# Three-stage transformer block in fp32r on one core: start addresses of the buffers that TensorE reads

## Chip, cores and metric

One Trainium2 chip, one core. The metric is the device time of one execution in microseconds; lower is better. Before the change three runs took 1192.39, 1195.64 and 1197.21 us, median 1195.64.

## What is computed

Three things in a row, all in fp32:

```python
# attention: 4 batches, 8 heads, 768 positions, head size 64
for c in range(24):                      # chunks of 32 queries
    k_full = [8 memory keys, keys c*32-16 ... c*32+40]
    out[:, :, chunk] = softmax(0.125 * q_c @ k_full.T) @ v_full
x = out as (3072, 512)

# mixture of experts: 8 experts, the best 2 for each token
noisy = x @ w_gate + log1p(exp(x @ w_noise)) * noise
top2, weights = two best of noisy, softmax over the two
x = sum over the two: weight * (relu(x @ w1[e]) @ w2[e])     # 512 -> 1024 -> 512

# dense stage
h = maximum(x @ u1, x @ u2, x @ u3)                           # 512 -> 768
result = h @ u_out                                            # 768 -> 512
```

## The kernel before

All engines run programs written out by hand, joined by semaphores. The work goes through the stages in turn.

**Attention** runs over 24 tiles of 128 tokens; its matmuls are short (moving rows of 64, 65 or 128 columns). Each tile's rows go to DRAM (`x_rows`), the gate's product is summed in PSUM. **Routing** on DVE then makes, for each of 55 tiles of 128 expert rows, the list of its tokens (`tokidx`), its expert, and a plan of when the pieces of the next expert's weights are due (`pieces_i`, `free_i`).

**Experts.** For each tile t, POOL gathers 128 rows of `x_rows`, SP transposes them by DMA, DVE joins the two 16-bit planes (`x_join`), ACT rounds to fp32r (`xTH`), and DVE takes the rest (`xT_low`, line 957, `xTL`). TensorE runs `up(t + 2)` and `down(t)` alternately (L1201 and L1219). Every product is made of three fp32r matmuls in the helper `mm3` (L1195 to L1199): high x high, high x low, low x high. In `up` the 128 x 128 blocks of `xTH` and `xTL` are the weights that are loaded, and rows of 512 columns of `wH` or `wL` move: 24 matmuls into `H_ps`. DVE and ACT copy `H_ps` out (L963, L623), SP transposes it by DMA, and DVE and ACT make `hTH` and `hTL`. `down` loads these as weights and moves 512 columns of `wH` or `wL`: 24 matmuls into `Y_ps`. `up` of the next tile waits for the `xTL` of its tile and for `H_ps` to be copied out.

The expert weights lie in two rings, `wH` and `wL`, with 16384 columns each (two experts). A piece is two chunks of 1024 columns: a DMA into `raw`, ACT's rounding into `wH` (L667), POOL's subtraction into `wL` (L464), and POOL's DMA of the chunk after next (L468). ACT does its part in `high_due(t)`, in program order between its copies for the tiles, and waits there for the transfer. After the eighth expert the dense stage's weights take the same way into slot 0 of the ring.

**Dense stage.** Six groups of 512 tokens. POOL gathers each token's two expert rows, DVE weighs and adds them, TensorE transposes them against `ident`, ACT and DVE make `x2TH` and `x2TL` (two buffers each, one per parity of the group). `three` (L1282) loads 128-column blocks of the dense weights `UH`, `UL` (in the rings) and moves 512 columns of `x2TH` or `x2TL` into `A_ps`; the first two column blocks of the first group are done in two halves of 256 columns. DVE takes the maximum of three, ACT and DVE split it into `h2H` and `h2L`. `down2` (L1319) loads 128-column blocks of `h2H` and `h2L` and moves 512 columns of `UOH` or `UOL` (in the rings) into `C_ps` and `X2_ps`. For even groups `h2H` and `h2L` are the buffers `h2H0` and `h2L0`, for odd ones the unused columns of the rings behind the dense weights (`last_stage`, L185).

**Memory.** `sb` takes the next free bytes of every partition, each buffer at a multiple of 32 bytes, in the order of the source. A scope that is closed gives its bytes back, so the stages' buffers lie over each other. The first buffer of the program starts at byte 16512 of the partition. Before the change `wH` and `wL` (65536 bytes each) come first, then `raw` (2 x 4096), `ident` (512), `wg` (256), `hm` (2 x 2048), the small tables, and then the buffers of the stage. A row of 512 columns has 2048 bytes, a block of 128 columns 512.

Of the kernel before, what the change touches and what calls it, by code (L numbers as in the profile page):

```python
# [6 lines left out]
F32 = mybir.dt.float32  # L7
BF16 = mybir.dt.bfloat16
F16 = mybir.dt.float16
F32R = mybir.dt.float32r  # L10
I32 = mybir.dt.int32
# [6 lines left out]
P = 128  # L18
# [14 lines left out]
U = N // P  # L33
DK = D // P
NE, F, TOPK = 8, 1024, 2
FK = F // P
T = TOPK * U + NE - 1
# [3 lines left out]
F2K = F2 // P  # L41
GT = 4
# [6 lines left out]
W2 = 3 * DK * F2 + F2K * D  # L49
RING = NSLOT * W  # L50
# [10 lines left out]
def build(nc, qT, kW, vW, wgn, noise, weights, out):  # L61
# [3 lines left out]
    with ExitStack() as ctx:  # L65
# [3 lines left out]
        def sb(name, shape, dt=F32, scope=ctx):  # L69
            return scope.enter_context(nc.sbuf_tensor(name, shape, dt))  # L70
# [3 lines left out]

        sc = ExitStack()
        sb("under_high_slot_0", [P, W], F32, sc)
        kB = [sb(f"kB{i}", [P, HP, KL], F32, sc) for i in range(2)]
# [6 lines left out]
        sc = ExitStack()  # L86
# [6 lines left out]
        wH = sb("wH", [P, RING], F32R)  # L93
        wL = sb("wL", [P, RING], F32R)
        raw = [sb(f"raw{i}", [P, CH]) for i in range(2)]
        ident = sb("ident", [P, P])
        wg = sb("wg", [P, DK, 2 * NE])

        hm = [sb(f"hm{i}", [P, GT * P]) for i in range(2)]
        noise_s = hm[0][:, 0:NE * U].rearrange("p (e u) -> p e u", e=NE)  # L100
        rev8 = hm[0][:, NE * U:2 * NE * U].rearrange("p (e u) -> p e u", e=NE)
        iota_t = hm[0][:, 2 * NE * U:2 * NE * U + T + 2]
        seg = hm[1][:, 0:NE * U].rearrange("p (e u) -> p e u", e=NE)
        upto = sb("upto", [P, P], BF16)
        ones = sb("ones", [P, P], BF16)
        slot_i = sb("slot_i", [P, TOPK, U], I32)
        wt = sb("wt", [P, TOPK, U])
        tokidx = sb("tokidx", [P, T], I32)
        wofs_i = sb("wofs_i", [P, T], I32)
        wwait_i = sb("wwait_i", [P, T], I32)  # L110
        ntiles_i = sb("ntiles_i", [P, 1], I32)
# [5 lines left out]
        small = hm[1][:, 192:256].rearrange("p (r e) -> p r e", e=NE)  # L117
        small_i = hm[1][:, 256:272].bitcast(I32).rearrange("p (r e) -> p r e", e=NE)
        pairs_i = hm[1][:, 272:276].bitcast(I32).rearrange("p (r e) -> p r e", e=2)


        sc = ExitStack()
# [15 lines left out]
        sc = ExitStack()  # L138
# [16 lines left out]
        sc = ExitStack()  # L155
# [4 lines left out]
        hTp = sb("hTp", [P, 2 * FK, P], U16, sc)  # L160
        hc = sb("hc", [P, FK, P], F32, sc)
        ys = [sb(f"ys{i}", [P, D], F32, sc) for i in range(2)]
        ix = [sb(f"ix{i}", [P, 1], I32, sc) for i in range(2)]

        g_more = [sb(f"g_more{i}", [P, D], F32, sc) for i in range(4)]
        hTH = [sb(f"hTH{i}", [P, FK, P], F32R, sc) for i in range(2)]
# [5 lines left out]
        sc = ExitStack()  # L172
# [1 line left out]
        x2TH = [sb(f"x2TH{i}", [P, DK, GT * P], F32R, sc) for i in range(2)]  # L174
        x2TL = [sb(f"x2TL{i}", [P, DK, GT * P], F32R, sc) for i in range(2)]
        h2H0 = sb("h2H0", [P, F2K, GT * P], F32R, sc)
        h2L0 = sb("h2L0", [P, F2K, GT * P], F32R, sc)
        gb = [sb(f"gb{i}", [P, D], F32, sc) for i in range(2)]
        iy = [sb(f"iy{i}", [P, TOPK], I32, sc) for i in range(2)]
        sc.close()  # L180

        ga_first = [ga[0][:], ga[1][:], g_more[0][:], g_more[1][:]]
# [2 lines left out]
        def last_stage(w):  # L185
            return (w[:, 0:3 * DK * F2].rearrange("p (w k f) -> p w k f", w=3, k=DK),
                    w[:, 3 * DK * F2:W2].rearrange("p (k n) -> p k n", k=F2K),
                    w[:, W2:W2 + F2K * GT * P].rearrange("p (k n) -> p k n", k=F2K))

        UH, UOH, h2H1 = last_stage(wH)  # L190
        UL, UOL, h2L1 = last_stage(wL)
        h2H, h2L = [h2H0[:], h2H1], [h2L0[:], h2L1]

        os_ = [r[:, 0:D] for r in raw]

# [1 line left out]
        sc = ExitStack()  # L197
# [7 lines left out]
        sc = ExitStack()  # L205
# [4 lines left out]
        sc = ExitStack()  # L210
# [556 lines left out]
        def _(dve):  # L767
# [271 lines left out]

            def h2_low(g, f, j):  # L1040
                dve.wait_ge(h2H_ready, F2K * g + f + 1)
                dve.tensor_tensor(h2L[j][:, f], hm[f % 2][:], h2H[j][:, f].bitcast(F32),
                                  ALU.subtract).then_inc(h2L_ready, 1)

            def group(g, j, last=False):

                for f in range(F2K):
                    if not last and f < GT:
                        combine(GT * (g + 1) + f, g_landed[f % 2], 32 * ((GT // 2) * g + f // 2 + 2),
                                ga[f % 2][:], gb[f % 2][:])  # L1050
                    maxes(g, f)
                    if not last and 1 <= f <= GT:
                        x2T_low(g + 1, f - 1, 1 - j)
                    h2_low(g, f, j)
# [35 lines left out]
        def _(pe):  # L1090
# [96 lines left out]
            for m in range(TOPK * U):  # L1187
                if m % (TOPK * U // QT) == 0:
                    pe.wait_ge(r_onehot, m // (TOPK * U // QT) + 1)
                last = mm(G_ps[:, 0:T], onehot_r[:, :, m], onehot_t[:, :, m],  # L1190
                          start=(m == 0), stop=(m == TOPK * U - 1))
# [3 lines left out]
            def mm3(out_, xH, xL, wH_, wL_, first, last):  # L1195

                mm(out_, xH, wH_, start=first, stop=False)  # L1197
                mm(out_, xH, wL_, start=False, stop=False)  # L1198
                return mm(out_, xL, wH_, start=False, stop=last)  # L1199
# [119 lines left out]
            def down2(g, j, first=False, tokens=None):  # L1319

                pe.wait_ge(h2L_ready, F2K * (g + 1))
                pe.wait_ge(x2TL_ready, tokens)
                for n in range(GT):
                    if not (first and n < 2):
                        pe.wait_ge(o_ready, GT * g + n - 1)
                    to = C_ps[:] if n % 2 == 0 else X2_ps[:].rearrange("p k c -> p (k c)")
                    for f in range(F2K):
                        col = slice(n * P, (n + 1) * P)
                        last = mm3(to, h2H[j][:, f, col], h2L[j][:, f, col], UOH[:, f, :], UOL[:, f, :],
                                   f == 0, f == F2K - 1)  # L1330
                    last.then_inc(c_done, 1)

# [2 lines left out]
            up2(1, 1, second=True)  # L1335
            pe.wait_ge(w_split, NCH)
            down2(0, 0, True, 3 * GT)
            with pe.Fori(0, (NG - 4) // 2) as i:
                for j in range(2):
                    g = 2 * i + 2 + j  # L1340
                    up2(g, j)
                    down2(g - 1, 1 - j, tokens=GT * (g + 2))
            up2(NG - 2, 0)
            down2(NG - 3, 1, tokens=GT * NG)
            up2(NG - 1, 1, last_=True)
            down2(NG - 2, 0, tokens=GT * NG)
# [56 lines left out]
```

## Time and profile before

| | |
|---|---|
| runs | 1192.39, 1195.64, 1197.21 us |
| profiled execution | 1196.69 us; span of its instructions 1195.1 us |
| mean granted TensorE clock | 0.98 |
| PE busy | 1142.5 us, 96% of the span |
| DVE, ACT, POOL busy | 593.4, 379.1, 412.2 us |
| DMA | 165.71 MB, mean 139 GB/s |

The page's busy time of PE counts matmuls that overlap once; the mean length of one matmul includes its way through the array and is longer than the distance from one start to the next. Views of the timeline give each instruction's start and length, in order of start; a granted clock of 1.0 is 2.4 GHz.

### The profile page before, as it was taken

To read this page: it belongs to the slowest core of one execution; us is meant where nothing else is said; L and a number is where in the kernel's file an instruction comes from. 1 tells how busy PE (TensorE), PEld (TensorE's weight loads), DVE (VectorE), ACT (ScalarE), POOL (GpSimd) and SP (SyncE) were. 2 spreads that over 40 slices of the span, in tenths; PEclk is the share of its full clock that TensorE was granted. 3 is DMA by queue.
4 is the path that set the end of the run, shared out by engine and by line. 5 is a ranking of instruction groups with operands and counts; after the bars stand their busy time and mean duration, and the time that the engine had idled before them with its cause. 6 is when DMAs were issued, how large, how long until landed. Compare 5 with 4: busy or idle time off the path is not lost.

```text
span 1195.1 us, 22142 instructions
## 1 busy us (share of the span) xinstructions
PE 1142.5 (96%) x6683; PEld 954.0 (80%) x6684; DVE 593.4 (50%) x685; ACT 379.1 (32%) x511; POOL 412.2 (34%) x397
## 2 busy tenths in 40 slices
PE   7997869999999999999999998599999999999998
PEld 6996858888888888888888887488888888888887
DVE  5777747566474654755657453443532313132120
ACT  3666024434343442433434332212111112111111
POOL 4441155536364372653637435322110202010000
PEclk9999789999999999999999999699999999999999
DMA  9885267968788586776878769531111101110001
GB/s 349 325 302 202 71 157 204 229 119 209 164 209 183 142 203 158 165 199 139 193 173 200 186 140 152 150 89 53 53 50 39 53 36 53 53 36 18 18 9 62
DMA packets 215956, 165.71 MB, mean 139 GB/s; under 512 B 178048, under 2 KB 179712, under 8 KB 215872
## 3 DMA queue, kind: packets, MB, share of 16 engines
q1 hardware_dynamic: 190192, 86.56, 30.3%
q0 software_dynamic: 18032, 62.66, 19.5%
q10 hardware_dynamic: 7680, 15.73, 3.6%
q8 instruction: 40, 0.66, 0.2%
q14 instruction: 12, 0.10, 0.0%
HBM read 95.19 MB, written 28.31 MB: 103 GB/s over the span
## 4 chain that ended last, share of the span: by engine, by line
PE 79%; DMA 3%; issue 2%; POOL 2%; DVE 1%; ACT 1%; POOLq 0%; ACTq 0%; SPq 0%; DVEq 0%
PE A_ps L1197 8%; PE A_ps L1198 8%; PE A_ps L1199 8%; PE H_ps L1197 8%; PE Y_ps L1197 7%; PE H_ps L1198 7%; PE Y_ps L1198 7%; PE Y_ps L1199 7%; PE H_ps L1199 7%; DMA raw<-weights 1%; PE C_ps L1199 1%; PE X_ps L1199 1%; PE C_ps L1198 1%; PE X_ps L1198 1%; PE C_ps L1197 1%
## 5 line engine op out<-in xcount | busy, mean ns | idle before, releaser
L464 POOL TENSOR_TENSOR wL<-raw,wH 128x1024 f32 (+1 forms) x68 | 174.7, 2570 | 129.0 <-ACT wH L667 124.4
L1197 PE MATMUL H_ps<-wH,xTH 128*128 (+1 forms) x424 | 169.2, 399 | 9.2 <-DVE hp L963 5.4
L1197 PE MATMUL A_ps<-x2TH,wH 128*128 128x512 f32 (+1 forms) x456 | 176.4, 387 | 1.4 <-DVE x2TL L1028 1.4
L969 DVE COPY hc<-hTp 128x2048 uint16<-128x2048 uint16 x55 | 107.1, 1948 | 136.9 <-DMA hTp<-hp 136.8
L1199 PE MATMUL A_ps<-x2TH,wL 128*128 128x512 f32 (+1 forms) x456 | 174.4, 382 | 0.0
L1198 PE MATMUL A_ps<-x2TL,wH 128*128 128x512 f32 (+1 forms) x456 | 174.4, 382 | 0.0
L1198 PE MATMUL H_ps<-wL,xTH 128*128 (+1 forms) x424 | 168.5, 397 | 0.0
L1197 PE MATMUL Y_ps<-wH,hTH 128*128 x424 | 166.4, 393 | 1.7 <-DVE hTL L974 1.7
L1199 PE MATMUL H_ps<-wH,xTL 128*128 (+1 forms) x424 | 166.4, 393 | 0.0
L1198 PE MATMUL Y_ps<-wL,hTH 128*128 x424 | 166.0, 391 | 0.0
L1199 PE MATMUL Y_ps<-wH,hTL 128*128 x424 | 165.9, 391 | 0.0
L1036 DVE TENSOR_TENSOR hm<-hm,A_ps 128x512 f32<-128x512 f32 x36 | 24.7, 687 | 206.8 <-ACT hm L726 206.7
L963 DVE COPY hp<-H_ps 128x1024 uint16<-128x1024 uint16 x55 | 67.2, 1221 | 104.4 <-PE H_ps L1199 104.4
L1197 PEld LDWEIGHTS H_ps<-wH,xTH 128*128 128x128 f32 x424 | 80.6, 190 | 31.4 <-issue 13.3
L1197 PEld LDWEIGHTS A_ps<-x2TH,wH 128*128 128x128 f32 x456 | 85.6, 188 | 19.6 <-DVE x2TL L1028 1.6
L1199 PEld LDWEIGHTS A_ps<-x2TH,wL 128*128 128x128 f32 x456 | 85.6, 188 | 18.7
L1198 PEld LDWEIGHTS A_ps<-x2TL,wH 128*128 128x128 f32 x456 | 85.6, 188 | 17.6
L623 ACT COPY hp<-H_ps 128x1024 uint16<-128x1024 uint16 x54 | 54.7, 1012 | 139.0 <-PE H_ps L1199 98.0
L1197 PEld LDWEIGHTS Y_ps<-wH,hTH 128*128 128x128 f32 x424 | 80.3, 189 | 19.0 <-issue 2.1
L1199 PEld LDWEIGHTS H_ps<-wH,xTL 128*128 128x128 f32 x424 | 80.6, 190 | 18.2
L1199 PEld LDWEIGHTS Y_ps<-wH,hTL 128*128 128x128 f32 x424 | 80.2, 189 | 16.9
L1198 PEld LDWEIGHTS Y_ps<-wL,hTH 128*128 128x128 f32 x424 | 80.3, 189 | 16.7
(188 smaller groups left out, 1641.5 us busy)
## 6 DMA issues: line engine op xcount, KB each, us to landing
raw<-weights POOLq DMA_DIRECT2D x68, 512.0 KB, 4.5
y_rows<-ys ACTq DMA_DIRECT2D x53, 256.0 KB, 2.8
vS<-vW SPq DMA_DIRECT2D x24, 520.0 KB, 5.9
qs<-qT SPq DMA_DIRECT2D x24, 256.0 KB, 4.6
x_rows<-xp SPq DMA_DIRECT2D x24, 256.0 KB, 3.9
out<-raw SPq DMA_DIRECT2D x24, 256.0 KB, 2.0
kB<-kW SPq DMA_DIRECT2D x6, 892.0 KB, 8.6
raw<-weights SPq DMA_DIRECT2D x8, 512.0 KB, 3.8
```

The costliest lines, as they stand in the source:

```text
L464: pool.tensor_tensor(wL[:, bass.ds(at, CH)], raw[j][:], wH[:, bass.ds(at, CH)].bitcast(F32), ALU.subtract).then_inc(w_split, 1)
L623: act.copy(hp3[:, :, 0:F // 2], H_bits[:, :, 0:F // 2]).then_inc(h_first, 1)
L963: dve.tensor_copy(hp3[:, :, F // 2:F], H_bits[:, :, F // 2:F]).then_inc(h_second, 1)
L969: dve.tensor_copy(hc[:].bitcast(U16).rearrange("p k (c two) -> p two k c", two=2), hTp[:].rearrange("p (two k) c -> p two k c", two=2)).th ...
L1036: dve.tensor_tensor(hm[f % 2][:], hm[f % 2][:], a[:, 1], ALU.max).then_inc(max_ab, 1)
L1197: mm(out_, xH, wH_, start=first, stop=False)
L1198: mm(out_, xH, wL_, start=False, stop=False)
L1199: return mm(out_, xL, wH_, start=False, stop=last)
```

## The change

Seven small buffers (`ident`, `wg`, `upto`, `ones`, `slot_i`, `wt`, `tokidx`) and a filler are allocated ahead of everything, and a second filler stands ahead of the stages' buffers. `ix` and `iy` leave their stages' scopes for the permanent part. `h2L0` loses its last two rows, which now lie in the last 1024 columns of `wL`; `h2L` becomes a function that finds the row. No instruction is added, removed or moved.

```diff
+        ident = sb("ident", [P, P])
+        wg = sb("wg", [P, DK, 2 * NE])
+        upto = sb("upto", [P, P], BF16)
+        ones = sb("ones", [P, P], BF16)
+        slot_i = sb("slot_i", [P, TOPK, U], I32)
+        wt = sb("wt", [P, TOPK, U])
+        tokidx = sb("tokidx", [P, T], I32)
+        sb("to_row_9", [P, 8])
...
         raw = [sb(f"raw{i}", [P, CH]) for i in range(2)]
-        ident = sb("ident", [P, P])
-        wg = sb("wg", [P, DK, 2 * NE])
...
-        upto = sb("upto", [P, P], BF16)
-        ones = sb("ones", [P, P], BF16)
-        slot_i = sb("slot_i", [P, TOPK, U], I32)
-        wt = sb("wt", [P, TOPK, U])
-        tokidx = sb("tokidx", [P, T], I32)
...
+        ix = [sb(f"ix{i}", [P, 1], I32) for i in range(2)]
+        iy = [sb(f"iy{i}", [P, TOPK], I32) for i in range(2)]
+        sb("to_row_80", [P, 8])
...
-        ix = [sb(f"ix{i}", [P, 1], I32, sc) for i in range(2)]
...
-        h2L0 = sb("h2L0", [P, F2K, GT * P], F32R, sc)
+        h2L0 = sb("h2L0", [P, F2K - 2, GT * P], F32R, sc)
         gb = [sb(f"gb{i}", [P, D], F32, sc) for i in range(2)]
-        iy = [sb(f"iy{i}", [P, TOPK], I32, sc) for i in range(2)]
...
-        h2H, h2L = [h2H0[:], h2H1], [h2L0[:], h2L1]
+        h2H = [h2H0[:], h2H1]
+        h2L0_end = wL[:, W2 + F2K * GT * P:RING].rearrange("p (k n) -> p k n", k=2)
+
+        def h2L(j, f):
+            if j == 0:
+                return h2L0[:, f] if f < F2K - 2 else h2L0_end[:, f - F2K + 2]
+            return h2L1[:, f]
...
-                dve.tensor_tensor(h2L[j][:, f], hm[f % 2][:], h2H[j][:, f].bitcast(F32),
+                dve.tensor_tensor(h2L(j, f), hm[f % 2][:], h2H[j][:, f].bitcast(F32),
...
-                        last = mm3(to, h2H[j][:, f, col], h2L[j][:, f, col], UOH[:, f, :], UOL[:, f, :],
+                        last = mm3(to, h2H[j][:, f, col], h2L(j, f)[:, col], UOH[:, f, :], UOL[:, f, :],
```

## Rows read from the trace of the kernel before

**Rows 1.** The page, part 1: busy us, share of the span, instructions.

```profile
PE 1142.5 (96%) x6683; PEld 954.0 (80%) x6684; DVE 593.4 (50%) x685; ACT 379.1 (32%) x511; POOL 412.2 (34%) x397
```

**Rows 2.** Windows: stretch, length, each engine's busy us (instructions), granted clock, DMA.

```profile
176.00:265.00 89.00, 89.00 (x382) 72.72 (x383) 54.77 (x40) 34.47 (x41) 41.78 (x33) 0.98 0.81 187
265.00:698.00 433.00, 433.00 (x1897) 355.31 (x1896) 259.55 (x198) 170.87 (x205) 221.38 (x175) 1.00 0.76 178
698.00:743.00 45.00, 45.00 (x199) 36.65 (x197) 22.56 (x19) 17.21 (x21) 26.01 (x18) 1.00 0.78 156
...
790.00:1193.00 403.00, 401.62 (x1808) 326.82 (x1808) 115.94 (x175) 67.34 (x116) 46.31 (x56) 1.00 0.13 42
```

**Rows 3.** Timeline of PE, one tile of up and down: start, length, instruction.

```profile
495.99 0.39 PE L1197 MATMUL H_ps<-wH,xTH 128*128 x1
...
501.48 0.39 PE L1197 MATMUL Y_ps<-wH,hTH 128*128 x1
...
506.92 0.39 PE L1197 MATMUL H_ps<-wH,xTH 128*128 x1
```

**Rows 4.** Timeline of PE in the dense stage, 18 matmuls apart.

```profile
999.72 0.39 PE L1197 MATMUL A_ps<-x2TH,wH 128*128 128x512 f32 x1
...
1003.92 0.39 PE L1197 MATMUL A_ps<-x2TH,wH 128*128 128x512 f32 x1
```

**Rows 5.** Timeline of PE, output products: even group, odd group; each 18 matmuls apart.

```profile
898.23 0.39 PE L1197 MATMUL X_ps<-wH,h2H 128*128 128x512 f32 x1
...
902.35 0.39 PE L1197 MATMUL A_ps<-x2TH,wH 128*128 128x512 f32 x1
...
1099.82 0.39 PE L1197 MATMUL C_ps<-wH 128*128 128x512 f32 x1
...
1103.90 0.39 PE L1197 MATMUL X_ps<-wH 128*128 128x512 f32 x1
```

**Rows 6.** PE at half clock, 9 apart; transposes of ident: cold, warm, length of one.

```profile
755.48 0.63 PE L1197 MATMUL Y_ps<-wH,hTH 128*128 x1
...
759.32 0.62 PE L1197 MATMUL Y_ps<-wH,hTH 128*128 x1
...
121.75 2.55 PE L1096 MATMUL T_ps<-ident 128*128 128x128 f32 x11
...
L1096 PE MATMUL T_ps<-ident x11: 417/417/417, 121.8 to 123.9; 128*128 128x128 f32 x11
...
144.77 2.46 PE L1096 MATMUL W_ps<-ident 128*128 128x128 f32 x21
...
L1096 PE MATMUL W_ps<-ident x67: 272/273/273, 144.8 to 152.0; 128*128 128x128 f32 x67
```

**Rows 7.** Timeline of DVE and PE: xTL at an expert's first piece, and an ordinary one.

```profile
262.58 2.88 DVE L957 TENSOR_TENSOR xTL<-xc,xTH 128x512 fp32r<-128x512 f32 x1
...
265.60 0.49 PE L1197 MATMUL H_ps<-wH,xTH 128*128 x1
...
503.95 0.69 DVE L957 TENSOR_TENSOR xTL<-xc,xTH 128x512 fp32r<-128x512 f32 x1
```

**Rows 8.** Experts' end: ACT's last copy, PE's wait, chain's transfer, median transfer.

```profile
748.45 1.04 ACT L667 CAST wH<-raw 128x1024 f32 x1 [10.43 <-DMA raw<-weights]
...
PE H_ps L1239 <- ACT hp L623: 8.4, 1, 8.4
...
734.64 13.63 DMA raw<-weights
...
raw<-weights POOLq DMA_DIRECT2D x56, 512.0 KB, 4.5
```

**Rows 9.** One group by form in the dense stage: busy us, mean ns, idle before.

```profile
L1197 PE MATMUL A_ps<-x2TH,wH 128*128 128x512 f32 x408 | 162.8, 399 | 0.0
```

**Rows 10.** Timeline of PE, half-width products, 26 apart.

```profile
785.00 0.28 PE L1197 MATMUL A_ps<-x2TH,wH 128*128 128x256 f32 x1
...
787.95 0.28 PE L1199 MATMUL A_ps<-x2TH,wL 128*128 128x256 f32 x1
```

## The prediction

> **What bounds the kernel now.** I read the page's busy shares first, then busy time by stage, and last the start times of single matmuls on the timeline. PE is busy for nearly the whole span [rows 1]. By stage, PE has no idle time from 176 to 743 us (the experts) and next to none from 790 us to the end (the dense stage) [rows 2]. So in these two stages the time is the number of matmuls times the distance between two of their starts; nothing else enters while PE stays the last to finish. The "mean ns" of a group (395) is no use for this: matmuls overlap, so I divide stretches of the timeline by the number of starts in them.
>
> The reader should see four distances, all for the same instruction (128 columns of weights, a moving row of 512 fp32r values, that is 2048 bytes), all at a granted clock of 1.0:
> - H_ps 228.8 ns (5.49 us for 24) and Y_ps 226.7 ns (5.44 us for 24) [rows 3];
> - A_ps 233.3 ns (4.20 us for 18) [rows 4];
> - the output product with h2H0/h2L0 as weights 228.9 ns (4.12 us for 18), with the copy that lies in the weight ring 226.7 ns (4.08 us for 18) [rows 5].
>
> At a granted clock of 0.5 (1.2 GHz) the distance is 3.84 us for 9, or 426.7 ns, exactly 512 columns at 1.2 GHz [rows 6]. Half of that is 213.3 ns. So at 2.4 GHz between 13 and 20 ns per matmul are not the array's work. They appear only when the array could take data at the full rate, so I read them as time in which an operand comes too slowly. The transposes of ident read a row of only 512 bytes: 21 of them span 2.46 us and one lasts 0.273, so the distance is 109.4 ns; 11 cold ones span 2.55 us with 0.417 for one, so 213.3 ns, half of which is 106.7 [rows 6]. Their excess at full clock is 2.7 ns. That gives my floor for a 512-column matmul whose operands arrive in time: 213.3 + 2.7 = 216.0 ns.
>
> The Trainium skill ("TensorE: Matmul & The Clock Gate", section "Back-to-back issue gap") gives N/2.4 + 2.5 ns for a warm matmul, 215.8 ns here, which the 109.4 ns of the transposes agrees with and the 226.7 to 233.3 ns of the large products do not.
>
> **Where the operands lie.** The allocator's first byte is 16512 of the partition, 128 above a multiple of 2048. Adding up the declared sizes in steps of 32 bytes gives, as the remainder by 2048: wH, wL, ident 128; xTH, xTL, x2TH, x2TL, h2H0, h2L0 1856; hTH, hTL 1920. So the moving row begins at 128 in H, Y and the output products, and at 1856 in A; the weights begin at 1856 plus a multiple of 512 in H and in the output products of even groups. Sorted by this, the distances fall into order: a moving row at 1856 costs 6.6 ns over one at 128 (A against Y), weights at 1856 cost about 2.2 ns over those at 1920 or 128 (H against Y, the two halves of [rows 5]). The position of an operand matters, then, and no large product here has its moving row on a multiple of 2048: every one runs over such a multiple.
>
> **The change, part by part.** No engine instruction, DMA or wait is added or removed; every queue keeps its order. The seven small buffers moved to the front take 1888 bytes and the filler 32; 16512 + 1920 = 18432 = 9 x 2048. The second filler does the same ahead of the stage buffers. By the same addition, every operand of the 512-column products then begins at 0, the weights at multiples of 512.
>
> *Experts (176 to 698 us).* 382 + 1897 = 2279 matmuls [rows 2], half at 228.8 and half at 226.7, mean 227.7. The trace has no aligned case, so the new distance is bounded by 216.0 below and by the worst distance in the trace, 233.3, above. I take 216.0, because the rows point that way: the excess shrinks as position improves, and it is gone for the short reads of ident. 2279 x 11.7 ns = 26.7 us. Part of it doesn't arrive. At the first weight piece of an expert, DVE's xTL takes 2.88 us instead of 0.69, beside POOL's subtraction, and PE starts H_ps 0.14 us behind it [rows 7]. I find seven such tiles, and three more right after 176 us. xTL's chain starts when H_ps ends, so at these ten the 24 matmuls of Y_ps beneath it (24 x 10.7 ns = 0.26 us) are gained and waited for again: 2.6 us. On the other tiles xTL ends at 504.64 for a start at 506.92 [rows 3, 7], 2.3 us of slack of which 0.26 goes. Left: 24.1 us.
>
> *The experts' end (698 to 763 us).* ACT, which also moves H_ps out, waits there for the last weight pieces; its last copy starts at 748.45 after 10.43 us of waiting, and PE waits 8.4 us for ACT [rows 8]. Four pieces pass through DMA, ACT and POOL at their own pace. A faster PE only arrives earlier, so the 199 matmuls of the stretch [rows 2] lose their 199 x 11.7 ns = 2.3 us and I count nothing; the matmuls after the wait are at the low clock, where [rows 6] show no excess. One weight transfer there takes 13.63 us where the median is 4.5 [rows 8]: if it falls otherwise, up to 9 us come back. That bound goes into the range, not the sum.
>
> *Dense stage.* A_ps has three groups of 408, one for each line of mm3 [rows 9]: 1224 x (233.3 - 216.0) = 21.2 us. The output products are 6 groups x 4 token tiles x 6 rows x 3 = 432 by the loops, half with h2H0/h2L0: 216 x 12.9 ns + 216 x 10.7 ns = 5.1 us. The 144 half-width ones stand at 2.95 us for 26, 113.5 ns [rows 10]; against 109.4 that is at most 0.6 us. ACT and DVE are busy for 67 and 116 us of 403 [rows 2], so they follow. The two rows of h2L0 in the end of wL are written by the same DVE instructions; the last reader of those bytes before is the last expert's Y_ps, long done. Nothing.
>
> *Attention, gate, routing (0 to 176 us).* These matmuls are short and their pace is set by transfers and by DVE; I cost the new positions there at nothing.
>
> **The sum.** 24.1 + 21.2 + 5.1 + 0.6 = 51.0 us. The profiled execution took 1196.69 us (span 1195.1 and 1.6 around it), so it would take 1145.7. The median of the runs is 1.05 lower: **1144.6 us**.
>
> **Rivals.**
> *Only a small granule counts.* The positions 128 and 1920 are multiples of 128, 1856 only of 64. If being on a multiple of 128 is all that helps, then Y_ps is already at its best and everything ends at 226.7. For it: Y_ps and the ring half of [rows 5] agree to the tenth with weights at 1920 and at 128; and half-width products keep 113.5 ns, 4 above the transposes, though their moving rows run from 832 to 1856 in one half and from 1856 in the other, so crossing a multiple of 2048 shows nothing there. Against: the transposes' 2.7 ns. Gain: A 1224 x 6.6 = 8.1, H 1140 x 2.1 = 2.4, output 216 x 2.2 = 0.5; 11.0 us, **1184.6 us**.
> *Half the excess goes*, say to 221 ns: 3935 matmuls x 5 ns = 19.7 us less gained, **1164 us**.
> *Nothing.* What I sort by position could go by role (which tile moves, which is loaded); then A, H and Y keep their distances: **1195.6 us**. The Trainium skill ("SBUF — State Buffer", "Specifications (TRN2)") has cachelines of 16 bytes, each crossing to a new line paying; by that rule all of 128, 1856, 1920 and 0 are equally good and this is the outcome.
> *Slower.* After the change the weights and the moving row always begin at equal remainders by 512. That weights' position costs 2.2 ns shows that the two reads touch each other. If equal positions collide, every product goes to the worst distance in the trace, 233.3: 2279 x 5.6 + 432 x 5.5 ns = +15.2 us, **1210.8 us**. It decides as soon as the common distance is over 229.5 ns, today's mean over the 3935. Against it: the ring half of [rows 5] has both operands at 128 and is among the fastest.
>
> **How the numbers follow.** Forecast (216.0) 0.50; about half the excess 0.10; small granule 0.20; nothing 0.13; slower 0.07. About 0.5%, 6 us, is what can be told from no change. The first three are faster (0.80), the fourth the same, the fifth slower. The range takes in the first three: from 1144.6 less the 9 us of the late transfer, 1135, to 1184.6 and some 3 us of spread, 1188.
>
> **What would show it.** Right: 24 starts of Y_ps in about 5.18 us, 18 of A_ps in 3.89, PE idle at the experts' end longer by some 2 us, the late xTL unchanged in length, the dense stage near 376 us for 403. Wrong: Y_ps still at 226.7 with A_ps down to it (small granule); all four distances as before (nothing); Y_ps up to 229.5 or more (collision); or distances of 216 with new PE waits for xTL or hTL on most tiles, in which case the 2.3 us of slack was misread.

## Result, and the profile after

The changed kernel takes 1180.63 us (median of 6 runs, 1177.89 to 1186.8) against 1194.95 before; ratio 0.9879, interval 0.9855 to 0.9904. It is faster, by 1.2%, but by 14 us and not by the 51 forecast. The profiled execution took 1181.95 us, span 1180.4.

The timeline of PE answers [rows 3] and [rows 4]: one tile of the experts, then A_ps (start, length, instruction):

```profile
496.48 0.39 PE L1206 MATMUL H_ps<-wH,xTH 128*128 x1
...
501.92 0.39 PE L1206 MATMUL Y_ps<-wH,hTH 128*128 x1
...
997.54 0.39 PE L1206 MATMUL A_ps<-x2TH,wH 128*128 128x512 f32 x1
...
1001.62 0.39 PE L1206 MATMUL A_ps<-x2TH,wH 128*128 128x512 f32 x1
```

H_ps: 5.44 us for 24, or 226.7 ns (228.8 before). A_ps: 4.08 us for 18, or 226.7 ns (233.3). Y_ps and the output products are at 226.7 too. Everything has come down to the distance that Y_ps had before, and nothing below it. The half-width products are slower: over all 144 of them the mean distance is 119.8 ns against 114.7 before (113.5 in the stretch of [rows 10]).

The stages by the windows of PE's activity (length, busy us of PE, PEld, DVE, ACT, POOL, clock, DMA share, GB/s):

```profile
265.00:698.00 433.00, 433.00 (x1906) 357.02 (x1905) 257.32 (x198) 171.38 (x206) 222.49 (x176) 1.00 0.71 179
698.00:743.00 45.00, 44.54 (x197) 36.21 (x195) 24.22 (x21) 18.13 (x22) 26.72 (x19) 1.00 0.71 165
...
790.00:1178.00 388.00, 386.98 (x1751) 320.22 (x1749) 113.28 (x170) 66.26 (x115) 44.29 (x54) 1.00 0.13 42
```

The experts' 433 us hold 1906 matmuls for 1897 [rows 2]: nine more, 2 us. And the busy share of the DMA engines is 0.71 for 0.76, at nearly the same GB/s. That was in no step of the prediction.

To see where 14.7 us of span went, the same instructions can be followed in both traces. The stretch from the last matmul of the last H_ps to the first of A_ps has these ends, first before, then after:

```profile
731.71 0.39 PE L1199 MATMUL H_ps<-wH,xTL 128*128 x1
...
779.21 0.36 PE L1197 MATMUL A_ps<-x2TH,wH 128*128 128x256 f32 x1
```

```profile
731.02 0.39 PE L1208 MATMUL H_ps<-wH,xTL 128*128 x1
...
771.71 0.36 PE L1206 MATMUL A_ps<-x2TH,wH 128*128 128x256 f32 x1
```

47.5 us became 40.7. The account, in us, after less before: up to the start of the third H_ps +0.5; from there to the last H_ps -1.2; this stretch -6.8; half-width products +0.7; the rest of A_ps and the products between -7.4; last output products -0.5. So TensorE's products gave some 8 us, and the experts' end, where the products set nothing, nearly as much. ACT's last weight copy there, against [rows 8]:

```profile
741.59 1.05 ACT L676 CAST wH<-raw 128x1024 f32 x1 [4.39 <-DMA raw<-weights]
```

It starts 10.6 us behind the last matmul of H_ps, where it was 16.7 before; that is some 6 of the 6.8 us.

### The profile page after: what moved, and what is told of

The parts are those of the page before. It is cut to its first block, busy times and chain, and to the rows that moved or that the text cites. A ratio compares the mean times of both kernels' runs of the same rounds, so it can differ in the third digit from the quotient of the medians.

```text
span 1180.4 us, 22142 instructions
## 1 busy us (share of the span) xinstructions
PE 1133.9 (96%) x6683; PEld 956.3 (81%) x6684; DVE 585.2 (50%) x685; ACT 378.8 (32%) x511; POOL 410.4 (35%) x397
## 4 chain that ended last, share of the span: by engine, by line
PE 82%; DMA 2%; issue 1%; DVE 1%; POOL 1%; ACT 0%; ACTq 0%; POOLq 0%; SPq 0%; DVEq 0%
PE A_ps L1206 8%; PE A_ps L1208 8%; PE A_ps L1207 8%; PE H_ps L1206 8%; PE Y_ps L1206 8%; PE Y_ps L1208 8%; PE Y_ps L1207 8%; PE H_ps L1207 8%; PE H_ps L1208 8%; DMA hTp<-hp 2%; PE C_ps L1206 1%; PE X_ps L1206 1%; PE C_ps L1207 1%; PE X_ps L1207 1%; PE X_ps L1208 1%; PE C_ps L1208 1%
## 5 line engine op out<-in xcount | busy, mean ns | idle before, releaser
L978 DVE COPY hc<-hTp 128x2048 uint16<-128x2048 uint16 x55 | 109.6, 1994 | 129.1 <-DMA hTp<-hp 129.1
L1207 PEld LDWEIGHTS H_ps<-wL,xTH 128*128 128x128 f32 x424 | 80.8, 190 | 16.6
```

Source lines behind the costliest of these rows:

```text
L978: dve.tensor_copy(hc[:].bitcast(U16).rearrange("p k (c two) -> p two k c", two=2), hTp[:].rearrange("p (two k) c -> p two k c", two=2)).th ...
```

## Experiments

The remainders below are starts of buffers above a multiple of 2048. Kernels called "none of the computation" write zeros and run only matmuls on constant operands, 36 for each case; the distance is taken over the last 23.

**1. A grid of starts.** None of the computation; in a loop over remainders:

```diff
+ for m in (0, 32, 64, 96, 128, 192, 256, 512, 1024, 1856):     # moving row
+     for s in (the same):                                     # weights
+         36 x matmul(A, st[s ...: 128 columns], mv[m ...: 512 columns])
```

> A kernel that does none of the computation (its output is zeros): runs of 36 fp32r matmuls, 128 weight columns and 512 moving columns each, for each of 10 x 10 starting remainders of moving row and weights (0, 32, 64, 96, 128, 192, 256, 512, 1024, 1856 bytes above a multiple of 2048). Small absolute granule of 128 (theory A): 226.7 ns wherever both remainders are multiples of 128, 229 with only the weights off, 233 with only the moving row off, and worst with both off. Relative position (theory B): 226.7 on the whole diagonal, whatever the common remainder, 64 included. Floor of 216 somewhere (theory C, what is left of the prediction): at least one pair of remainders gives 216 to 218 ns. If none does, 13 ns over 213.3 belong to the fp32r matmul itself.

Distances in ns (a line is a start of the moving row, a column a start of the weights):

```
row \ weights  0     32    64    96    128   192   256   512   1024  1856
0            226.7 233.4 233.4 234.1 232.7 229.0 226.7 226.7 226.6 233.4
64           228.9 233.3 226.7 233.4 233.4 232.1 228.7 228.7 228.7 226.7
128          232.8 233.4 228.8 233.3 226.7 233.4 232.2 232.1 232.3 228.9
1856         229.1 233.3 226.7 233.4 233.5 232.2 228.8 228.8 228.8 226.7
```

(The six rows left out follow the same rule: those for 256, 512 and 1024 repeat that for 0.) The diagonal is 226.7 throughout, 64 included; 0, 256, 512 and 1024 are alike; and only the difference counts, modulo 256: weights 64 further cost 6.7 ns, 192 further 2.3, 128 further 6.0. This is theory B, the one of the relative position. It gives the distances of the kernel before to within 0.3 ns: H_ps weights 192 further (229), A_ps weights 64 further (233.3), Y_ps equal modulo 256. Theory A, with multiples of 128, falls: 128 further costs 6 ns. So does the floor: of 100 pairs none is under 226.6.

**2. Only ix moved.** The smallest edit that makes all differences zero:

```diff
-        ix = [sb(f"ix{i}", [P, 1], I32, sc) for i in range(2)]
...
         m_s = sb("m_s", [P, 8, U])
+        ix = [sb(f"ix{i}", [P, 1], I32) for i in range(2)]
```

> The kernel before, with only the two index buffers ix moved to the permanent part, so that the stages' buffers begin at 1920 above a multiple of 2048 and hTH, hTL stay at 1920; wH and wL stay at 128. Theory A (granule 128): all products at 226.7 ns and a time of 1180 to 1184 us, ratio 0.988, the same as the full change. Rival (multiples of 2048, or of 256 or more, matter): A_ps stays above 228 ns and less than half of the 14 us comes.

1185.27 us, ratio 0.9916 (0.9889 to 0.9943). In the trace all products of 512 columns are at 226.7 ns. So one line gives the whole TensorE part. But it lay 4 to 5 us above the full change.

**3. Stages' buffers 64 further, rings at 0.** In the changed kernel:

```diff
-        sb("to_row_80", [P, 8])
+        sb("to_row_80", [P, 24])
```

> The changed kernel with the stages' buffers 64 bytes further, the rings still at 0. Theories A and B: H_ps back to 229 ns, A_ps back to 233, Y_ps now off as well (its weights are at 64) and at 229; so 1195 us or a little more. If the gain came from the rings or from ident instead, the distances stay at 226.7.

1207.02 us, one run. The same kernel in ten runs:

> Stage buffers 64 bytes further than in the changed kernel. Theory B2: 8 to 12 us slower than the kernel before, because H_ps, Y_ps and the even output products are at 233.4 (weights minus row = 64) and A_ps at 229 (192).

1200.98 us, ratio 1.0045 (1.0016 to 1.0075): slower than before, by 6 us and not by the 8 to 12 expected. In its timeline the 24 of H_ps take 5.60 us, 233.3 ns:

```profile
516.15 0.39 PE L1206 MATMUL H_ps<-wH,xTH 128*128 x1
...
521.75 0.39 PE L1206 MATMUL Y_ps<-wH,hTH 128*128 x1
```

The positions can cost 20 us against the changed kernel, with not one instruction different. (Not all of it is TensorE's: the buffers of the stages that DMA reads and writes lie at 64 here too, see experiments 5 and 6.) The first expectation named 229 for H_ps, from the sign of the difference in the kernel before; by the grid it must be 233.4, which the second expectation said and the trace shows.

**4. Everything 64 further, rings too.**

```diff
-        sb("to_row_9", [P, 8])
+        sb("to_row_9", [P, 24])
```

> The changed kernel with everything behind the small buffers 64 bytes further, rings too: moving rows and weights all begin at 64 above a multiple of 2048. Theory B (relative position): 226.7 ns everywhere and about 1181 us. Theory A (absolute granule): A_ps and H_ps both at 233 or more, 1200 us or more.

1186.3 us, ratio 0.9933 (0.9905 to 0.9961); all products at 226.7. For the distances it is the relative position, but the time is again some 5 us above the full change, and not the 1181 us expected.

**5. Is that second distance real?** The full change and the one-line edit on one chip:

> The changed kernel as it is, on the same chip as the next two. About 1181 us, ratio 0.988.

> The kernel before with only ix moved, beside the full change on one chip. Theory B2: equal to the full change within 3 us, since all products stand at 226.7 in both. Rival: multiples of 2048 give something else beside (transfers, copies), then the full change is 4 us or more ahead, as the medians of two separate sessions suggest (1180.6 and 1185.3).

1180.03 us (0.9869, 0.9829 to 0.9908) and 1188.04 us (0.9933, 0.9906 to 0.996). Eight apart with equal products: theory B alone doesn't hold the whole gain. The traffic view of the two profiles, from 265 to 698 us, has the queue of the transposes (packets, MB, share of 16 engines' time), first before, then after, then the one-line edit:

```profile
q1 hardware_dynamic: 123741, 31.03, 39.2%
```

```profile
q1 hardware_dynamic: 125001, 31.36, 34.3%
```

```profile
q1 hardware_dynamic: 123837, 31.07, 41.4%
```

0.392 x 433 us x 16 / 123741 is 21.9 ns for a packet; after, 19.0; with ix alone moved, 23.2. Nearly all these packets have about 256 bytes (31.03 MB / 123741 is 251). In the full change the large buffers that DMA reads and writes in the experts and the dense stage begin at multiples of 256; before, most were at 64 modulo 256 (`raw` and `xTp` at 128), with ix moved they are at 128. The Trainium skill ("DMA: Bandwidth & Descriptors", "How a descriptor splits into AXI transactions") says that, by the vendor's account, a transaction covers at most 256 bytes and starts at a 256-byte boundary, so that a 256-byte descriptor that starts elsewhere takes two. The packet times agree in direction; that the packets are split so is not seen in a trace.

**6. The two parts taken apart.** Four kernels on one chip: the full change; the same 256 further (`to_row_9` of 72 columns); 128 further (40 columns); and the DMA part alone, the changed kernel with

```diff
-        sb("to_row_9", [P, 8])
+        sb("to_row_9", [P, 8 + 16])
-        sb("under_high_slot_0", [P, W], F32, sc)
+        sb("under_high_slot_0", [P, W + 48], F32, sc)
         wL = sb("wL", [P, RING], F32R)
+        sb("behind_rings", [P, 48])
...
+        sb("before_hT", [P, 16], F32, sc)
         hTH = ...; hTL = ...
+        sb("behind_hT", [P, 48], F32, sc)
```

> The changed kernel as it is, on the same chip as the next three: 1180 us, ratio 0.987 to 0.988, 256-byte packets of the transposes at 19 to 20 ns on average.

> The changed kernel 256 bytes further, so that every large buffer begins at 256 above a multiple of 2048. Theory (two parts: weights and moving row equal modulo 256 for TensorE; buffers that DMA reads and writes at multiples of 256): same as the full change within 3 us, 226.7 ns, packets at 19 to 20 ns. Rival, multiples of 2048 matter: 4 us or more slower than the full change.

> The changed kernel 128 bytes further, every large buffer at 128 above a multiple of 2048. Two-part theory: 226.7 ns everywhere, but packets back at 22 to 23 ns, and the time of the run with only ix moved, 1185 to 1188 us, 4 to 8 us above the full change. If the distance between the full change and the run with only ix moved was chance, it equals the full change within 3 us.

> TensorE's operands keep the distances modulo 256 that they have in the kernel before (rings at 64, hTH and hTL at 64, the others at 0), and only the buffers that DMA reads and writes come to multiples of 256. Two-part theory: H_ps 229, A_ps 233, Y_ps 226.7 as before, packets at 19 to 20 ns, and 1187 to 1191 us: 4 to 8 us under the kernel before. If DMA positions are worth nothing: 1194 to 1196 us.

| | products | DMA buffers mod 256 | us | ratio to before (interval) |
|---|---|---|---|---|
| full change | 226.7 | 0 | 1180.78 | 0.9881 (0.9844 to 0.9919) |
| 256 further | 226.7 | 0 | 1180.17 | 0.9857 (0.9821 to 0.9893) |
| 128 further | 226.7 | 128 | 1185.59 | 0.9896 (0.9861 to 0.9931) |
| DMA part alone | as before | 0 | 1189.78 | 0.9956 (0.9932 to 0.998) |

The DMA part alone gives 5 us, its interval clear of 1. Its products are the old ones (H_ps 5.49 us for 24 in its timeline, as in [rows 3]), and from the first matmul of A_ps to the last of the kernel it takes 412.0 us, where before it was 412.1 and in the full change 404.9:

```profile
507.86 0.39 PE L1209 MATMUL H_ps<-wH,xTH 128*128 x1
...
513.35 0.39 PE L1209 MATMUL Y_ps<-wH,hTH 128*128 x1
```

and its transposes are at 19.3 ns a packet, those of the kernel 128 further at 23.6; in the traffic views from 265 to 698 us:

```profile
q1 hardware_dynamic: 124238, 31.16, 34.7%
```

```profile
q1 hardware_dynamic: 125440, 31.47, 42.8%
```

256 is enough; 2048 shows nothing more for either part. The engines' own instructions do not explain the 5 us: POOL's subtraction of a chunk has a median of 2.43 us before, 2.42 in the full change and 2.43 with the DMA part alone, ACT's rounding 1.05 in all three. The intervals of the first three rows overlap, so the 5 us between 0 and the other remainders rest less on that pair than on four medians with equal products that lie at 1185.27 to 1188.04 us (experiments 2, 4, 5 and the third row here), against four at 1180.03 to 1180.78 with DMA's buffers at multiples of 256. The place is the experts' end: from the last H_ps to the first A_ps the five profiles with DMA buffers at multiples of 256 take 38.7 to 41.0 us (40.7, 38.7, 41.0, 40.6, 39.9), the seven without 41.9 to 47.5 (47.5, 46.2, 47.2, 46.3, 42.2, 41.9, 46.4). Twice it came out nearly as short without them, so this is a tendency of a stretch that lives on transfers, not a fixed sum. Nor does it hang on the last weight copy alone: in the profile of the kernel 128 further that copy starts 11.4 us behind the last H_ps, nearly as early as in the full change, and the stretch still takes 46.4. One transpose takes long there:

```profile
735.77 10.94 DMA hTp<-hp
```

**7. Why 226.7 and not 216?** None of the computation; finer differences, fewer weight columns, shorter rows, bf16:

> Again none of the computation, only runs of 36 matmuls. Theory B2: what counts is the start of the weights minus the start of the moving row, modulo 256 bytes, because the load of the next weights is read while the row moves; the rest at equal starts, 13.3 ns over 213.3, is the same meeting at its least. Then (1) fine distances of 4 to 252 bytes lie between 226.7 and 234.1 and none is lower; (2) loading fewer weight columns (96, 64, 32) at equal starts brings the distance down in proportion, from 226.7 towards 216; (3) bf16 operands, which read half the bytes, stand at 216 whatever the shift. Theory D: the 13.3 ns belong to a moving row of 4-byte values alone: (2) stays at 226.7 with fewer weight columns. Theory C2 (a low spot was missed): one of the fine distances gives under 220 ns, and the kernel could have it. For shorter rows (448 to 128 columns) B2 expects the same absolute excess as long as the row lasts longer than the load, so a larger share.

```
weights further by   4     8    16    48   112   176   208   240   252
                   232.4 230.7 233.3 233.3 233.3 229.7 233.3 228.3 226.7
columns moved        512    448    384    320    256    192    128
equal starts        226.7  202.7  173.3  146.7  120.0  111.7  111.6
weights 64 further  233.4  202.3  174.8  146.7  117.8  111.6  111.6
weights 192 further 228.7  199.9  173.3  146.7  117.8  111.7  111.5
weight columns     128    96    64    32                      (equal starts)
                  226.7  230.0 229.7 231.7
bf16, weights 0, 32, 64 or 128 further, or 64 ahead: 215.8
```

No difference is below 226.7, so theory C2 is out. Loading fewer weight columns does not help, so theory B2's price for the 13 ns at equal starts is out too. At equal starts an fp32r matmul of 256, 320, 384 or 512 columns costs its columns plus 13.3 ns, one of 448 columns 16.0. B2 expected the price of unequal starts to stay with shorter rows. It does not: with 320 columns or fewer none of the eight shifts costs anything, with 448 a shift of 192 is faster than equal starts, and with 256 equal starts are the slowest of the eight (117.3 to 119.8 for the others). So equal starts are a rule for 512 columns, worth up to 3 ns at 384, and none below.

bf16 stands at 215.8 whatever the shift, as expected, 2.5 over its columns, as the formula that the Trainium skill ("TensorE: Matmul & The Clock Gate", section "Back-to-back issue gap") gives for an isolated warm matmul has it. Here the matmuls' starts have to be read with care: four of the 180 records are missing, and 24 distances counted as 23 look like 225.2 ns. The weight loads are complete:

```profile
L73 PE MATMUL A<-mvb,stb 128*128 128x512 bf16 x176 | 38.6, 379 | 0.2
...
545.97 38.53 PEld L73 LDWEIGHTS A<-mvb,stb 128*128 128x128 bf16 x180 [0.27 <-issue]
```

The first two loads start 15 ns apart and the last takes 0.10 us; what is left, 38.42 us for 178 distances, is 215.8 ns over all five cases.

Then the row read from fewer bytes, the same block over and over:

> None of the computation, runs of 36 fp32r matmuls, 128 weight columns and 512 moving columns, at equal starts and with the weights 64 bytes further. The moving row or the weights are read from fewer bytes: the same element again and again, or a block of 8, 16, 64, 256 or 512 bytes repeated. Theory B2 (two reads meet): with the weights taken from one element the distance falls to 216 at both shifts, and the shift of 64 costs nothing any more; the same with the moving row from one element. Theory D (the 13.3 ns over 213.3 belong to a row of 4-byte values as such): all stay at 226.7 or more at equal starts.

```
block of the row    whole row   4, 8 or 16 B   64 B   256 B   512 B   weights from one element
equal starts        226.7        215.8       242.0  226.7   226.7          231.3
weights 64 further  233.4        215.8       242.2  233.3   233.3          231.7
```

In the timeline, the whole row (5.22 us between two starts 23 apart) and the row of one element (4.97):

```profile
32.02 0.84 PE L86 MATMUL A<-mv,st 128*128 128x512 f32 x3
...
37.24 0.84 PE L86 MATMUL A<-mv,st 128*128 128x512 f32 x3
...
40.07 0.81 PE L86 MATMUL A<-mv,st 128*128 128x512 f32 x3
...
45.04 0.81 PE L86 MATMUL A<-mv,st 128*128 128x512 f32 x3
```

The floor of 216 is there for fp32r, but in these cases only when the row comes from 16 bytes or fewer. With the weights from one element B2 expected 216 too, and it is 231.3: the 13 ns at equal starts are not shown to be a meeting of the two reads. The price of the shift does vanish when either side is read from one element (row: 215.8 at both starts; weights: 231.7 against 231.3), so that part needs both reads. Last, other orders of reading the row, and as little as one weight column:

> None of the computation, runs of 36 fp32r matmuls. First the moving row in other orders (blocks of 32, 64, 128 bytes repeated; then whole rows read in 16- to 256-byte blocks that jump by 64 to 1024 bytes), at equal starts and with the weights 64 bytes further; then the plain row with 1, 4, 8, 16, 32 and 64 weight columns. If the row's read alone, in the order of its bytes, is what lasts 13 ns too long, then the number of weight columns changes nothing down to 1, and some order may reach 216. If it is the meeting with the weights' read, 1 to 8 weight columns give 216 to 218 ns and the orders change little. Blocks of 64 bytes repeated were at 242; blocks of 32 should be worse or equal, blocks of 128 between 226.7 and 242.

32 bytes repeated: 216.7; 64: 241.4; 128: 236.5. Whole rows in blocks that jump: 226.7 to 276.1 at equal starts, none better than the plain order. One weight column: 231.3; four 231.3, eight 226.7. So the 13 ns do not go away with fewer weight columns, and no placement or order of a whole row tried here takes them away. Their cause stays open. The expectation that 32 bytes would be as bad as 64 was wrong.

## Why the prediction was wrong, point by point

- **What bounds the kernel** was right: matmuls times their distance in the experts and the dense stage. No new PE wait appeared on ordinary tiles.
- **The step that failed** is "I take 216.0, because the rows point that way". The aligned distance measured 226.7, so the products gave some 8 us and not 51. I read the order 1856, 128, (0) as a scale on which 0 would be best. What the rows held was not the place of one operand but the difference of the two, and [rows 5] had it already at zero in the odd groups: both operands at 128, 226.7 ns. The floor came from the transposes of ident, whose 512 bytes take 256 clock periods, half the rate at which a row of 512 fp32r values must be fed. (For the same reason the formula that the prediction cites agrees with their excess of 2.7 ns only: for 128 columns at 2.4 GHz it gives 55.8 ns, not 109.4.) A bf16 row, at half the rate too, has an excess of 2.5; at the full rate experiment 7 shows 13 ns or more for every row of 512 values read from more than 32 bytes.
- **The half-width products**, which I cited for the small granule, were a hint in the right direction. Their price had the wrong sign: 119.8 ns, +0.7 us for -0.6. Experiment 7 has equal starts as the slowest case for 256 columns, 120.0 ns; that they stood as low as 114.7 before is not explained by it (117.8 with weights 64 further).
- **The rival of the small granule** named the outcome for the products (226.7 everywhere, 11 us) with the wrong reason: 128 is no granule (experiment 1). Of its 8.6 us for A_ps and the output products, 7.9 came. In the changed kernel the distance swings between some 225 and 236 ns for about 10 matmuls after each batch of four transposes, 231 on average, before it settles at 226.7. That its 11.0 us came near the measured 14 is in part luck: TensorE's products gave some 8, and the rest came at the experts' end, where it has nothing.
- **The collision rival** had equal positions as the bad case; for 512 columns they are the best one. Unequal ones cost what it feared (experiment 3).
- **The rival "nothing"** fell with the grid: the starts 0, 64, 128 and 192 are all multiples of 16, and give 226.7 to 233.4 ns.
- **The range** holds the measured time, because it took in the small granule; the mechanism of the sum did not come.
- **The experts' end.** The forecast gave it nothing in the sum, and the range 9 us for the late transfer. 6.8 us came in the pair of profiles, some 5 in the times of experiments 5 and 6, and through a part of the change that I had costed at nothing without a sentence: DMA's own buffers move too. The page's queue table was there to be read against the starts (mostly 64 modulo 256).
- **The ten late xTL tiles** were not put to the test: the loss was to scale with what Y_ps gains, and Y_ps gained nothing.

## What to carry to other kernels

Look at the remainders modulo 256 of what TensorE reads. For fp32r matmuls of 512 columns the weights and the moving row should begin equally, whatever that remainder is; a difference of 64 costs 3%. At 320 columns or fewer, and in bf16, equal starts gained nothing here. Put the buffers of small DMA packets, transposes above all, at multiples of 256. Before a change is costed at a floor, check that the floor's row feeds the array at the same rate as the instruction that is costed; if some group in the trace already has the new condition, its distance is the forecast.

## What the hardware showed that I had not expected

- A 512-column fp32r matmul has a distance of 226.7 ns at best, 13.3 over its columns at 2.4 GHz, and 215.8 only with a row from 16 bytes or fewer (216.7 from 32); at 1.2 GHz it has no excess [rows 6].
- A 64-byte block read again and again is slower (242 ns) than a whole row, and a row read in 16-byte blocks 256 bytes apart is slower still (276 ns; 246.7 with 128 bytes between, 226.7 with 64). Bytes 256 apart seem to share something that neighbouring ones don't; what it is stays open.
- bf16 is exempt: 215.8 ns with starts 0, 32, 64 or 128 apart.
- The price of unequal starts depends on the length of the row: 6.7 ns for 512 columns with weights 64 further, 1.5 for 384, nothing for 320.
- With 192 or 128 moving columns the distance is 111.5 to 111.7 ns at all eight shifts tried.
- Why weights that are fewer, or come from one element, are slower than 128 plain columns (231 for 226.7) was not found.
